# Two expert mixtures after a causal filter: tables, weight loads and one release moved at the start of the second mixture

## The chip, the core and the metric

The kernel runs on one core of one Trainium2 chip. The metric is device time in microseconds (us) of one execution; the median of three runs is compared. The core's engines are TensorE (PE, matrix products), VectorE (DVE), ScalarE (ACT), GpSimd (POOL) and SyncE (SP, which here only issues transfers). They run their own instruction streams and meet through semaphores.

## The reference

The input is 14336 rows of 192 numbers. A softmax-weighted causal filter over 7 positions comes first, then two mixtures of eight experts. Each mixture sends a row to one expert, which is chosen by the largest of eight logits; the first adds its result to the row and lets some rows skip, the second replaces the row.

```python
# first mixture: rows with x @ w_skip > 0
h = np.maximum(xc[mask] @ w1[e], 0.0)
y[mask] = gate_w[mask, None] * (h @ w2[e])
out[do_compute] = xc + y
...
# second mixture: every row
logits = x @ w_gate + modality_bias[modality_id]
h = np.maximum(x[mask] @ w1[e], 0.0)
out[mask] = gate_w[mask, None] * (h @ w2[e])
```

w1 of an expert is 192 x 1024, w2 is 1024 x 192, both float32 (786,432 bytes each).

## The kernel before

The filter stage routes each row and scatters it into `buckets` in the chip's memory, one region for each expert of each mixture. A mixture then works through units of 256 rows (`UNIT`) of one expert; a run of units with the same expert is a segment. The second mixture (`last` is true, `layer` is 1) has 57 units, and it is where the change is.

**One unit.** SP loads the rows into `ahead` two units early. ACT copies their high part into `split`, POOL subtracts to get the low part (`split_rows`). PE transposes them into `p_xt` (lines 1165 to 1168), ACT copies that to `xt`. PE then does the up products: 8 slices `f` of the hidden layer, five products each, in pairs (40 products, line 1176). After each pair ACT writes the high part `hid_hi` (line 1298, with the ReLU) and DVE the low part `hid_lo` (line 1425, `hidden(g, b)` for pair b = 0 to 3). PE does the down products (lines 1185 and 1189) into `p_y`, with `hid_lo` of pair b needed from slice 2b on (the semaphore `lo_done`). DVE's `finish(g)` multiplies `p_y` by the gate and writes `y_out` (lines 1404 to 1419); it first waits until the output of the unit before has been stored (`sent_done`). Its end raises `y_read`, on which wait PE's next down products (`p_y` is free), SP's load of the next gates and row numbers (`keep`), and POOL's two stores into `out` (line 385).

**The start of the second mixture** is written out by hand and overlaps the end of the first. Two early units, 0 and 1, have fixed places, so that they can start before the tables of the mixture are known. The tables are small DVE operations on one partition:

- `table_counts`: units of each expert (lines 314 to 330).
- `table_segs`: expert and first unit of each segment (lines 337 to 355). Its end raises `segs_known`, on which the loops of all engines depend.
- `table_steps` and `table_rows`: the row number of every unit, over 69 x 9 elements (lines 365, 366 and 373 to 375). Their end raises `tables_done`, after which SP can load the rows of unit 3.

Between them stand the last routing of the first mixture (`end.route`, `end.dest`) and the early units' `hidden` and `finish`. A `memset` of `valid` (line 1454) stands behind `end.dest`, since `end.route` writes `valid` and a later product reads it; this memset also gives PE the first `y_read`, for `p_y` after the first mixture. SP meanwhile clears tails of the buckets, loads `kept`, waits for `segs_known`, reads three table values into registers, loads the second expert's weights into `stage` (`load_weights`, four transfers), waits for `tables_done`, and loads unit 3's rows into `ahead` (line 1072). The order on DVE is

```python
hidden(0, 3)
table_counts(dve, 1)
dve.wait_ge(sent_done_of[0], (units_of_first[dve] + 1) * 16 * SUBS)
finish(0)
table_segs(dve, 1)
```

PE's order for an early unit is the up products, a wait for `y_read`, the down products with the transposes of the next unit among them (`turn`: ahead of slice 4 for unit 0, slice 6 for unit 1). From unit 2 on the transposes stand between up and down products. PE reads the row tables of the segments only ahead of unit 2.

Of the kernel before, what the change touches and what calls it, by code (L numbers as in the profile page):

```python
# [15 lines left out]
def conv_two_moes(nc, x, weight, w_skip, w_gate1, modality, w_gate2, bias2, w1, w2, w2_t, out):  # L16
# [17 lines left out]
    CL = 2 * E  # L34
# [21 lines left out]
    with ctx:  # L56
        def sb(name, shape, dt=F32):
            return ctx.enter_context(nc.sbuf_tensor(name, shape, dt))
# [62 lines left out]
        seg_w = [sb(f"seg_w{i}", [1, SEGS], I32) for i in range(2)]  # L121
# [5 lines left out]
        early_f = sb("early_f", [1, 2, 2])  # L127
# [29 lines left out]
        valid = sb("valid", [P, SUBS])  # L157
# [118 lines left out]

        def load_weights(sp, n):

            up = w1[bass.ds(n, 1), :, :] if not isinstance(n, int) else w1[n:n + 1, :, :]
            dn = w2[bass.ds(n, 1), :, :] if not isinstance(n, int) else w2[n:n + 1, :, :]  # L280
            sp.dma_start(stage[:, 0:F], up[0, 0:DA, :]).then_inc(w_loaded, 16)
            sp.dma_start(stage[0:DB, F:2 * F], up[0, DA:D, :]).then_inc(w_loaded, 16)
            sp.dma_start(stage[DB:2 * DB, F:2 * F], up[0, DA:D, :]).then_inc(w_loaded, 16)
            sp.dma_start(stage[:, 2 * F:].rearrange("p (f d) -> p f d", d=D),
                         dn[0, :, :].rearrange("(f p) d -> p f d", p=P)).then_inc(w_loaded, 16)

# [9 lines left out]
        def know_tails(dve, layer):  # L296
            c0 = layer * E
            nc.vector.tensor_copy(tails[layer][:, :], carry[0:1, c0:c0 + E]).then_inc(tails_known[layer], 1)
# [58 lines left out]
        def table_steps(dve, layer):  # L357

            def link(ins):
                table_link(dve, layer, ins)  # L360

            step_all = tabf[:, 3, 0:E + 1]
            wide = [1, MAXU, E + 1]
            unit_w = unit_no[:, :].unsqueeze(2).to_broadcast(wide)
            link(nc.vector.tensor_tensor(unit_t[:, :, :], unit_w, firsts.unsqueeze(1).to_broadcast(wide), ALU.is_ge))
            link(nc.vector.tensor_tensor(unit_t[:, :, :], unit_t[:, :, :], step_all.unsqueeze(1).to_broadcast(wide), ALU.mult))

        def table_rows(dve, layer):

            def link(ins):  # L370
                table_link(dve, layer, ins)

            link(nc.vector.tensor_reduce(unit_s[:, 0, :], unit_t[:, :, :], AX.X, ALU.add))
            link(nc.vector.scalar_tensor_tensor(unit_s[:, 1, :], unit_no[:, :], float(UNIT), unit_s[:, 0, :], ALU.mult, ALU.add))
            nc.vector.tensor_copy(unit_row[layer][:, EARLY[layer]:], unit_s[:, 1, :]).then_inc(tables_done[layer], 1)

        def table_units(dve, layer):

            table_segs(dve, layer)
            table_steps(dve, layer)  # L380
            table_rows(dve, layer)

        def store_rows(pool, place, src, to, sent):
            for t in range(SUBS):
# [544 lines left out]
        def mixture(layer, end=None):  # L929
            last = layer == 1  # L930
# [18 lines left out]
            y_read = y_read_of[layer]  # L949
# [34 lines left out]
            def sync(sp):  # L984
# [78 lines left out]
                pairs, before_it = counts(sp)  # L1063
                segs = sp.value_load(n_segs[layer][0:1, 0:1], min_val=2, max_val=E)
                if last:
                    load_weights(sp, sp.value_load(seg_w[layer][0:1, 1:2], min_val=0, max_val=CL - 1))
                    sp.wait_ge(tails_rest, 16 * 3)
                    sp.wait_ge(tails_act, 16 * 4)
                sp.wait_ge(tables_done[layer], 1)
                src = rows_of(EARLY[layer] + 1)  # L1070
                sp.wait_ge(split_done, EARLY[layer] + 1)
                sp.dma_start(ahead[:, :, :], src).then_inc(ahead_loaded, 16)
                if not last:
                    sp.wait_ge(w_hi, HI_PIECES)
                    sp.wait_ge(w_lo, LO_PIECES)
                    sp.wait_ge(w_lo2, LO2_PIECES)
                    load_weights(sp, sp.value_load(seg_w[layer][0:1, 1:2], min_val=0, max_val=CL - 1))
# [320 lines left out]
            def vector(dve):  # L1398
                def finish(g):

                    dve.wait_ge(kept_loaded, (g + 1) * 16)
                    if last:
                        dve.wait_ge(sent_done, (g + 1) * 16 * SUBS)
                        nc.vector.tensor_scalar(idx1[:, :], kept[:, :, TOK], -1.0, None, ALU.add)
                    else:

                        nc.vector.tensor_copy(rows1[:, :, GATE:ROW], kept[:, :, GATE:ROW])
                    gate = [kept[:, t, GATE:GATE + 1] for t in range(SUBS)]
                    for t in range(SUBS):
                        dve.wait_ge(y_ready, g * SUBS + (t + 1))  # L1410
                        if last:
                            ins = nc.vector.tensor_scalar(y_lo[:, t, 0:D], p_y[:, t, D:2 * D], gate[t], None, ALU.mult)  # L1412
                        else:
                            ins = nc.vector.scalar_tensor_tensor(y_lo[:, t, :], p_y[:, t, COLS:2 * COLS], gate[t], kept[:, t, 0:COLS], ALU.mult, ALU.add)
                        ins.then_inc(dve_chain, 1)
                    for t in range(SUBS):
                        dve.wait_ge(dve_chain, t + 1)
                        to = y_out[:, t, :] if last else rows1[:, t, 0:COLS]
                        ins = nc.vector.scalar_tensor_tensor(to, p_y[:, t, 0:COLS], gate[t], y_lo[:, t, 0:COLS], ALU.mult, ALU.add)  # L1419
                    ins.then_inc(y_read, 1)  # L1420
                    dve.sem_clear(dve_chain)

                def hidden(g, b):
                    dve.wait_ge(hi_done, g * NB + (b + 1))
                    nc.vector.scalar_tensor_tensor(hid_lo[:, 2 * b:2 * b + 2, :], p_h[:, b % HB, :].rearrange("p (f c) -> p f c", f=2),  # L1425
                                                   0.0, hid_hi[:, 2 * b:2 * b + 2, :].bitcast(F32), ALU.max, ALU.subtract)\
                      .then_inc(lo_done, 1)

                def split_rows(g):

                    dve.wait_ge(rows_hi_done, g + 1)
                    nc.vector.tensor_tensor(split[:, :, D + DB:2 * D], ahead[:, :, 0:DA], split[:, :, 0:DA].bitcast(F32), ALU.subtract)
                    nc.vector.tensor_tensor(split[:, :, D:D + DB], ahead[:, :, DA:D], split[:, :, DA:D].bitcast(F32), ALU.subtract)\
                      .then_inc(split_done, 1)

                def unit(g, n, k, slot, first):
                    for b in range(NB):
                        hidden(g, b)
                    if not last:
                        route(g)  # L1440
                    if first:
                        for q in range(N_UP):
                            dve.wait_ge(w_hi, (n + 1) * HI_PIECES + (q + 1))
                            split_lo(dve, nc.vector, 1 - slot, q, w_lo)
                    if not last:
                        dest(g)
                    finish(g)

                if last:
                    end.route(dve)  # L1450
                    hidden(0, 0)
                    hidden(0, 1)
                    end.dest(dve)
                    nc.vector.memset(valid[:, :], 0.0).then_inc(y_read, 1)  # L1454
                    know_tails(dve, 1)
                    hidden(0, 2)
                    hidden(0, 3)
                    table_counts(dve, 1)
                    dve.wait_ge(sent_done_of[0], (units_of_first[dve] + 1) * 16 * SUBS)
                    passed(dve)  # L1460
                    finish(0)
                    table_segs(dve, 1)
                    hidden(1, 0)
                    hidden(1, 1)
                    table_steps(dve, 1)
                    hidden(1, 2)
                    hidden(1, 3)
                    table_rows(dve, 1)
                    finish(1)
                elif EARLY[0]:  # L1470
                    nc.vector.memset(valid[:, :], 0.0).then_inc(y_read, 1)
                    split_rows(0)
                    table_counts(dve, 0)
                    for b in range(NB):
                        hidden(0, b)
                    table_units(dve, 0)
                    route(0)
                    dest(0)
                    finish(0)
                else:  # L1480
                    nc.vector.memset(valid[:, :], 0.0).then_inc(y_read, 1)
                dve.wait_ge(segs_known[layer], 1)
                pairs, before_it = counts(dve)
                segments(dve, pairs, before_it, unit)
# [69 lines left out]
```

## Time and profile before

| | us |
|---|---|
| median of 3 runs | 1146.4 |
| lowest and highest | 1143.15, 1146.57 |
| the profiled execution's own time | 1145.66 |
| its span, first to last instruction | 1143.9 |
| PE busy in it | 1082.0 (95%) |
| DVE busy | 666.3 (58%) |

The second mixture's up products begin near 562 us. Times in the rows are counted from the span's start. A row of a timeline gives the start, the time that it and its repeats took, the engine, the line and the tiles (output first), and in brackets how long the engine stood idle before it and what ended that.

### The profile page before, as it was taken

What the parts mean: (1) busy time and instruction counts of PE and PEld (TensorE: products, weight loads), DVE (VectorE), ACT (ScalarE), POOL (GpSimd) and SP (SyncE); (2) the same over time, 40 slices, a digit from 0 to 9 for tenths busy, and PEclk for the clock granted to TensorE, in tenths of its full rate; (3) what the DMA queues carried; (4) which work ended last, traced back from release to release, by engine and by line L of the source; (5) the groups of instructions that cost most, each with busy time, mean ns of one, the idle gap of its engine ahead of it and who ended that gap; (6) DMA issues with size and microseconds to landing.
All of it is one profiled execution on the core that took longest, in us unless ns stands there. A gap on an engine that the chain in (4) does not pass through costs nothing.

```text
span 1143.9 us, 26599 instructions
## 1 busy us (share of the span) xinstructions
PE 1082.0 (95%) x8405; PEld 1052.4 (92%) x8406; DVE 666.3 (58%) x1951; ACT 458.9 (40%) x864; POOL 467.8 (41%) x584
## 2 busy tenths in 40 slices
PE   5899996699999999999999999999999999999995
PEld 5778884699999999999999999999999999999995
DVE  4577878378777688688764444444444444444444
ACT  2444442154545355445343333333333333333333
POOL 5477777434243334343343333323322333323324
PEclk9899998699999999999999999999999999999998
DMA  5756753544242432441253111111111111111110
GB/s 152 186 161 174 203 156 114 144 123 120 61 116 60 129 104 60 129 115 52 72 145 107 43 43 37 41 43 39 43 39 42 43 42 36 43 43 42 40 39 23
DMA packets 85369, 97.28 MB, mean 85 GB/s; under 512 B 26706, under 2 KB 76198, under 8 KB 85330
## 3 DMA queue, kind: packets, MB, share of 16 engines
q1 hardware_dynamic: 68714, 67.08, 22.2%
q0 software_dynamic: 15072, 28.47, 7.8%
q10 hardware_dynamic: 1544, 1.26, 0.3%
q8 instruction: 17, 0.28, 0.1%
q14 instruction: 22, 0.18, 0.1%
HBM read 64.59 MB, written 33.96 MB: 86 GB/s over the span
## 4 chain that ended last, share of the span: by engine, by line
PE 84%; DVE 5%; issue 4%; POOL 3%; DMA 3%; ACT 1%; SPq 0%; DVEq 0%; ACTq 0%; POOLq 0%
PE banks L1176 37%; PE banks L1189 23%; PE banks L1185 11%; POOL buckets L535 2%; DVE valid L1367 2%; PE banks L563 2%; PE banks L1168 1%; DMA stage<-in_w 1%; PE banks L561 1%; PE banks L1165 1%; PE banks L1166 1%; PE banks L246 1%; PE banks L245 1%; PE banks L588 1%; PE banks L575 1%
## 5 line engine op out<-in xcount | busy, mean ns | idle before, releaser
L1176 PE MATMUL banks<-xt,w_up 128*128 128x256 f32 x3600 | 451.8, 284 | 3.8 <-issue 2.5
L1176 PEld LDWEIGHTS banks<-xt,w_up 128*128 128x128 f32 x3600 | 448.0, 191 | 5.6 <-issue 5.6
L1189 PE MATMUL banks<-w_dn,hid_hi 128*128 128x384 f32 (+1 forms) x1440 | 437.2, 367 | 2.3 <-DVE valid L1454 1.3
L1298 ACT ACTIVATE hid_hi<-banks 128x512 fp32r<-128x512 f32 x360 | 214.7, 597 | 493.5 <-PE banks L1176 493.5
L1185 PE MATMUL banks<-w_dn,hid_lo 128*128 128x192 f32 (+1 forms) x1440 | 357.7, 256 | 0.0
L1425 DVE SCALAR_TENSOR_TENSOR hid_lo<-banks,hid_hi 128x512 fp32r<-128x512 f32 x360 | 245.0, 690 | 165.4 <-ACT hid_hi L1298 161.3
L1185 PEld LDWEIGHTS banks<-w_dn,hid_lo 128*128 128x128 f32 x1440 | 275.6, 192 | 0.0
L1189 PEld LDWEIGHTS banks<-w_dn,hid_hi 128*128 128x128 f32 x1440 | 271.8, 189 | 2.7 <-DVE valid L1454 1.5
L385 POOL DMA_INDIRECT out<-y_both,idx x114 | 112.1, 983 | 242.5 <-DVE y_both L1419 207.2
L1096 POOL TENSOR_TENSOR split<-ahead,split 128x256 fp32r<-128x256 f32 x91 | 62.7, 690 | 264.8 <-ACT split L1287 264.8
L1412 DVE TENSOR_SCALAR y_both<-banks,kept 128x192 f32<-128x192 f32 x114 | 42.3, 413 | 179.7 <-PE banks L1189 179.7
L535 POOL DMA_INDIRECT buckets<-rows,idx x96 | 91.2, 950 | 45.4 <-issue 27.0
L385 POOL DMA_INDIRECT buckets<-sent,idx x66 | 65.0, 985 | 95.4 <-DVE idx L1394 85.3
L1283 ACT ACTIVATE xt<-banks 128x768 fp32r<-128x768 f32 x91 | 73.6, 809 | 11.2 <-PE banks L1168 11.2
L1165 PE MATMUL banks<-ident_r,split 128*128 128x128 f32 x182 | 42.2, 239 | 15.0 <-POOL split L1097 10.1
L1287 ACT ACTIVATE split<-ahead 128x384 fp32r<-128x384 f32 x92 | 47.9, 521 | 19.8 <-DMA ahead<-buckets 19.8
L1168 PE MATMUL banks<-ident_r,split 128*128 128x128 f32 x182 | 45.7, 251 | 0.0
L226 POOL TENSOR_TENSOR w_dn<-stage,w_dn 128x384 fp32r<-128x384 f32 x44 | 44.1, 1045 | 2.0 <-ACT w_dn L222 1.9
L1166 PE MATMUL banks<-ident_r,split 128*128 128x128 f32 x182 | 43.6, 240 | 0.0
L586 PE MATMUL banks<-gates_r,xt 128*112 128x36 f32 x128 | 42.0, 328 | 0.3 <-DVE xt L812 0.3
L1419 DVE SCALAR_TENSOR_TENSOR y_both<-banks,kept,y_both 128x192 f32<-128x192 f32 x114 | 41.8, 409 | 0.0
L563 PE MATMUL banks<-x_in,band 118*112 118x192 f32 x192 | 41.6, 341 | 0.0
(218 smaller groups left out, 1135.1 us busy)
## 6 DMA issues: line engine op xcount, KB each, us to landing
ahead<-buckets SPq DMA_DIRECT2D x92, 202.0 KB, 2.4
x_in<-in_x SPq DMA_DIRECT2D x16, 672.0 KB
stage<-in_w SPq DMA_DIRECT2D x11, 768.0 KB
kept<-buckets SPq DMA_DIRECT2D x33, 202.0 KB, 2.4
stage<-in_w SPq DMA_DIRECT2D x11, 512.0 KB
stage<-in_w SPq DMA_DIRECT2D x22, 256.0 KB
w_turned<-in_w_t SPq DMA_DIRECT2D x8, 512.0 KB, 6.6
buckets<-empty SPq DMA_DIRECT2D x14, 202.0 KB, 3.0
```

Source lines behind the costliest of these rows:

```text
L385: pool.indirect_dma_start(out=to, out_offset=bass.IndirectOffsetOnAxis(ap=place[:, t:t + 1], axis=0), in_=src[:, t, :], in_offset=None, bo ...
L535: pool.indirect_dma_start(out=buckets, out_offset=bass.IndirectOffsetOnAxis(ap=idx[:, SLOTS[i], t:t + 1], axis=0), in_=rows_of_group(i)[:, ...
L563: mm = nc.tensor.matmul(o, band[:, head, :], x_in[0:KP, k % 2, :, cols], start=True, stop=True)
L1096: nc.gpsimd.tensor_tensor(split[:, :, D + DB:2 * D], ahead[:, :, 0:DA], split[:, :, 0:DA].bitcast(F32), ALU.subtract)
L1166: nc.tensor.matmul(p_xt[:, UNIT + o:UNIT + o + P], split[:, t, D + DB:2 * D], ident_r[:, :], start=True, stop=True, is_transpose=True)
L1168: mm = nc.tensor.matmul(p_xt[:, 2 * UNIT + o:2 * UNIT + o + P], split[:, t, DA:DA + 2 * DB], ident_r[:, :], start=True, stop=True, is_tran ...
L1176: mm = nc.tensor.matmul(o, w_up[:, slot, w, f * P:(f + 1) * P], xt[:, a * UNIT:(a + 1) * UNIT], start=(m == 0), stop=(m == len(terms) - 1))
L1185: nc.tensor.matmul(p_y[:, t, 0:COLS], hid_lo[:, f, c], w_dn[:, slot, f, 0, 0:COLS], start=False, stop=False)
L1189: mm = nc.tensor.matmul(p_y[:, t, 0:2 * COLS], hid_hi[:, f, c], w_dn[:, slot, f, :, 0:COLS], start=(f == 0), stop=(f == FT - 1))
L1283: nc.scalar.activation(xt[:, :], p_xt[:, 0:3 * UNIT].bitcast(F32), ACT.Copy).then_inc(xt_read, 1)
L1298: nc.scalar.activation(hid_hi[:, 2 * b:2 * b + 2, :], p_h[:, b % HB, :].rearrange("p (f c) -> p f c", f=2), ACT.Relu).then_inc(hi_done, 1)
L1425: nc.vector.scalar_tensor_tensor(hid_lo[:, 2 * b:2 * b + 2, :], p_h[:, b % HB, :].rearrange("p (f c) -> p f c", f=2), 0.0, hid_hi[:, 2 * b ...
```

## The change

Three things move at the start of the second mixture; no other arithmetic is changed.

1. The memset that raises the first `y_read` stands ahead of `end.route`, and writes `early_f`, a small tile that nobody needs any more, instead of `valid`.
2. On DVE `table_segs` stands ahead of `finish(0)`, and `table_rows` directly behind `table_steps`, ahead of `hidden(1, 2)` and `hidden(1, 3)`.
3. SP's `load_weights` is cut in two. The w1 part (three transfers) stays where it was, the w2 part (one transfer) goes behind the load of unit 3's rows. For all other segments and for the first mixture the order is as it was.

```diff
         def load_weights(sp, n):
+            load_up(sp, n)
+            load_down(sp, n)
+
+        def load_up(sp, n):
...
             sp.dma_start(stage[:, 0:F], up[0, 0:DA, :]).then_inc(w_loaded, 16)
             sp.dma_start(stage[0:DB, F:2 * F], up[0, DA:D, :]).then_inc(w_loaded, 16)
             sp.dma_start(stage[DB:2 * DB, F:2 * F], up[0, DA:D, :]).then_inc(w_loaded, 16)
+
+        def load_down(sp, n):
...
             sp.dma_start(stage[:, 2 * F:].rearrange("p (f d) -> p f d", d=D),
                          dn[0, :, :].rearrange("(f p) d -> p f d", p=P)).then_inc(w_loaded, 16)
...
                 if last:
-                    load_weights(sp, sp.value_load(seg_w[layer][0:1, 1:2], min_val=0, max_val=CL - 1))
+                    second = sp.value_load(seg_w[layer][0:1, 1:2], min_val=0, max_val=CL - 1)
+                    load_up(sp, second)
                     sp.wait_ge(tails_rest, 16 * 3)
                     sp.wait_ge(tails_act, 16 * 4)
                 sp.wait_ge(tables_done[layer], 1)
                 src = rows_of(EARLY[layer] + 1)
                 sp.wait_ge(split_done, EARLY[layer] + 1)
                 sp.dma_start(ahead[:, :, :], src).then_inc(ahead_loaded, 16)
-                if not last:
+                if last:
+                    load_down(sp, second)
+                else:
...
                 if last:
+                    nc.vector.memset(early_f[:, 0, :], 0.0).then_inc(y_read, 1)
                     end.route(dve)
                     hidden(0, 0)
                     hidden(0, 1)
                     end.dest(dve)
-                    nc.vector.memset(valid[:, :], 0.0).then_inc(y_read, 1)
                     know_tails(dve, 1)
                     hidden(0, 2)
                     hidden(0, 3)
                     table_counts(dve, 1)
+                    table_segs(dve, 1)
                     dve.wait_ge(sent_done_of[0], (units_of_first[dve] + 1) * 16 * SUBS)
                     passed(dve)
                     finish(0)
-                    table_segs(dve, 1)
                     hidden(1, 0)
                     hidden(1, 1)
                     table_steps(dve, 1)
+                    table_rows(dve, 1)
                     hidden(1, 2)
                     hidden(1, 3)
-                    table_rows(dve, 1)
                     finish(1)
```

On DVE, at the end of the first mixture, the order of before is this (`place` and `idx_end` belong to `end.dest`, the double `hid_lo` rows are `hidden(0, 0)` with `hidden(0, 1)`):

```order
L1384 RECIPROCAL rows<-den 128x2
L1425 SCALAR_TENSOR_TENSOR hid_lo<-banks,hid_hi 128x512 x2
L1389 TENSOR_TENSOR place<-banks,carry 128x16
...
L1394 TENSOR_TENSOR idx_end<-dest_f,skipped 128x2
L1395 ISA
L1454 MEMSET valid 128x2
L298 CAST tails<-carry 1x8
L1425 SCALAR_TENSOR_TENSOR hid_lo<-banks,hid_hi 128x512 x2
```

The same engine of the changed kernel, from the end of the first mixture's loop:

```order
L970 COMPARE_AND_BRANCH
L1455 MEMSET early_f 1x2
L1371 REGISTER_ALU
L1372 TENSOR_SCALAR valid<-rows 128x2
...
L1389 RECIPROCAL rows<-den 128x2
L1430 SCALAR_TENSOR_TENSOR hid_lo<-banks,hid_hi 128x512 x2
L1394 TENSOR_TENSOR place<-banks,carry 128x16
```

The memset now comes before the eleven operations of `end.route`, two of `hid_lo` and the five of `end.dest`.

Further on in DVE's stream, behind `table_counts`, before (line 1404 opens a `finish`, line 337 `table_segs`, line 365 `table_steps`, line 373 `table_rows`):

```order
L1404 TENSOR_SCALAR idx<-kept 128x2
L1412 TENSOR_SCALAR y_both<-banks,kept 128x192 x2
L1419 SCALAR_TENSOR_TENSOR y_both<-banks,kept,y_both 128x192 x2
L1421 ISA
L337 CAST n_segs<-tabf 1x1
...
L355 TENSOR_SCALAR seg_start<-tabf 1x10
L1425 SCALAR_TENSOR_TENSOR hid_lo<-banks,hid_hi 128x512 x2
L365 TENSOR_TENSOR unit_all<-unit_no,tabf 1x621
L366 TENSOR_TENSOR unit_all<-unit_all,tabf 1x621
L1425 SCALAR_TENSOR_TENSOR hid_lo<-banks,hid_hi 128x512 x2
L373 TENSOR_REDUCE unit_s<-unit_all 1x69
```

The same place of the changed kernel, where line 1409 opens `finish`, line 345 `table_segs`, line 373 `table_steps` and line 381 `table_rows`:

```order
L345 CAST n_segs<-tabf 1x1
...
L363 TENSOR_SCALAR seg_start<-tabf 1x10
L1465 ISA
L1409 TENSOR_SCALAR idx<-kept 128x2
L1417 TENSOR_SCALAR y_both<-banks,kept 128x192 x2
L1424 SCALAR_TENSOR_TENSOR y_both<-banks,kept,y_both 128x192 x2
L1426 ISA
L1430 SCALAR_TENSOR_TENSOR hid_lo<-banks,hid_hi 128x512 x2
L373 TENSOR_TENSOR unit_all<-unit_no,tabf 1x621
L374 TENSOR_TENSOR unit_all<-unit_all,tabf 1x621
L381 TENSOR_REDUCE unit_s<-unit_all 1x69
```

The eleven operations of `table_segs` went ahead of `finish(0)`, and the three of `table_rows` ahead of the last two of `hid_lo`.

SP's stream, from the load of `kept` for unit 1, before:

```order
L1017 DMA kept<-buckets 128x2x2
...
L281 DMA stage<-in_w 128x1024
L282 ISA
L282 DMA stage<-in_w 64x1024
L283 DMA stage<-in_w 64x1024
L284 DMA stage<-in_w 128x8x192
L986 TENSOR_LOAD unit_row
L986 ISA x2
L1072 ISA
L1072 DMA ahead<-buckets 128x404
```

And in the changed kernel:

```order
L1019 DMA kept<-buckets 128x2x2
...
L285 DMA stage<-in_w 128x1024
L286 ISA
L286 DMA stage<-in_w 64x1024
L287 DMA stage<-in_w 64x1024
L988 TENSOR_LOAD unit_row
L988 ISA x2
L1075 ISA
L1075 DMA ahead<-buckets 128x404
L292 DMA stage<-in_w 128x8x192
```

Only the w2 transfer changed its place: it is now behind unit 3's rows.

## Rows read from the trace of the kernel before

**Rows 1.** Waits, PE, 560 to 1143 us: total, times, longest

```profile
core 0 of [0], span 1143.9 us
...
PE banks L1189 <- DVE valid L1454: 1.3, 1, 1.3
PE banks L1189 <- DVE hid_lo L1425: 1.0, 1, 1.0
PE banks L1176 <- issue: 0.7, 1, 0.7
PE banks L1165 <- POOL split L1097: 0.5, 1, 0.5
```

**Rows 2.** Timeline of PE, 555 to 610 us

```profile
568.36 0.45 PE L1189 MATMUL banks<-w_dn,hid_hi 128*128 128x384 f32 x1 [1.29 <-DVE valid L1454]
...
578.37 0.34 PE L1189 MATMUL banks<-w_dn,hid_hi 128*128 128x384 f32 x1
...
584.32 5.05 PE L1176 MATMUL banks<-xt,w_up 128*128 128x256 f32 x40 [0.66 <-issue]
...
591.62 0.44 PE L1189 MATMUL banks<-w_dn,hid_hi 128*128 128x384 f32 x1 [1.01 <-DVE hid_lo L1425]
...
596.32 4.96 PE L1176 MATMUL banks<-xt,w_up 128*128 128x256 f32 x40
...
601.58 0.41 PE L1189 MATMUL banks<-w_dn,hid_hi 128*128 128x384 f32 x1
```

**Rows 3.** Timeline of DVE, 550 to 610 us

```profile
566.21 1.29 DVE L1425 SCALAR_TENSOR_TENSOR hid_lo<-banks,hid_hi 128x512 fp32r<-128x512 f32 x2 [0.32 <-DVE rows L1384]
...
571.91 0.16 DVE L330 TENSOR_TENSOR_SCAN tabf<-tabf,zeros 1x8 f32<-1x8 f32 x1
572.38 0.17 DVE L1404 TENSOR_SCALAR idx<-kept 128x2 int32<-128x2 f32 x1 [0.31 <-DVE tabf L330]
573.49 0.74 DVE L1412 TENSOR_SCALAR y_both<-banks,kept 128x192 f32<-128x192 f32 x2 [0.94 <-PE banks L1189]
...
574.80 0.13 DVE L337 CAST n_segs<-tabf 1x1 int32<-1x1 f32 x1
...
576.44 1.27 DVE L1425 SCALAR_TENSOR_TENSOR hid_lo<-banks,hid_hi 128x512 fp32r<-128x512 f32 x2
577.64 0.78 DVE L365 TENSOR_TENSOR unit_all<-unit_no,tabf 1x621 f32<-1x621 f32 x1
...
579.29 1.29 DVE L1425 SCALAR_TENSOR_TENSOR hid_lo<-banks,hid_hi 128x512 fp32r<-128x512 f32 x2
580.49 0.78 DVE L373 TENSOR_REDUCE unit_s<-unit_all 1x69 f32<-1x621 f32 x1
...
581.56 0.18 DVE L375 CAST unit_row<-unit_s 1x69 int32<-1x69 f32 x1
587.62 0.17 DVE L1404 TENSOR_SCALAR idx<-kept 128x2 int32<-128x2 f32 x1 [5.88 <-DMA out<-y_both,idx]
```

**Rows 4.** Timeline of SP's queue, 545 to 625 us

```profile
575.09 0.60 SPq L1017 DMA_DIRECT2D kept<-buckets  x1
578.62 0.36 SPq L281 DMA_DIRECT2D stage<-in_w  x1
...
582.58 0.35 SPq L1072 DMA_DIRECT2D ahead<-buckets  x1
```

**Rows 5.** Timeline of ACT, 555 to 615 us

```profile
588.07 0.53 ACT L1287 ACTIVATE split<-ahead 128x384 fp32r<-128x384 f32 x1 [4.79 <-DMA ahead<-buckets]
```

**Rows 6.** Timeline of POOL, 555 to 615 us

```profile
581.65 0.97 POOL L385 DMA_INDIRECT out<-y_both,idx  x1 [0.30 <-issue]
```

**Rows 7.** Transfers by queue in 580:584, 584:585, 586:587 us: packets, MB, share

```profile
q1 hardware_dynamic: 404, 1.07, 93.5%
...
q0 software_dynamic: 35, 0.07, 25.6%
...
q0 software_dynamic: 48, 0.10, 30.7%
```

More of the change, by code:

```diff
@@ L277, in load_weights @@
         def load_weights(sp, n):
+            load_up(sp, n)
+            load_down(sp, n)
+        def load_up(sp, n):
             up = w1[bass.ds(n, 1), :, :] if not isinstance(n, int) else w1[n:n + 1, :, :]
-            dn = w2[bass.ds(n, 1), :, :] if not isinstance(n, int) else w2[n:n + 1, :, :]
             sp.dma_start(stage[:, 0:F], up[0, 0:DA, :]).then_inc(w_loaded, 16)
@@ L283, in load_weights @@
             sp.dma_start(stage[DB:2 * DB, F:2 * F], up[0, DA:D, :]).then_inc(w_loaded, 16)
+        def load_down(sp, n):
+            dn = w2[bass.ds(n, 1), :, :] if not isinstance(n, int) else w2[n:n + 1, :, :]
             sp.dma_start(stage[:, 2 * F:].rearrange("p (f d) -> p f d", d=D),
@@ L375, in table_rows @@
             nc.vector.tensor_copy(unit_row[layer][:, EARLY[layer]:], unit_s[:, 1, :]).then_inc(tables_done[layer], 1)
[L377 to L381, printed above, removed]
         def store_rows(pool, place, src, to, sent):
@@ L1475, in vector @@
                         hidden(0, b)
-                    table_units(dve, 0)
+                    table_segs(dve, 0)
+                    table_steps(dve, 0)
+                    table_rows(dve, 0)
                     route(0)
```

## The prediction

> **What bounds the kernel now.** I began with PE's waits from the start of the second mixture to the end of the program, since PE is busy in 95% of the span. There are four, and only four, worth a row [rows 1]: 1.3 us behind the memset of line 1454, 0.7 us of its own register work, 0.5 us for POOL's split and 1.0 us for a `hid_lo`. Together 3.5 us, all of them ahead of 592 us. So whatever the change does well, it can give at most these 3.5 us, and the 0.7 us is untouched: 2.8 us. PE's timeline gives their places [rows 2]. The down products of unit 0 start at 568.36, held by the memset. Those of unit 1 start at 578.37, and unit 2's up products at 584.32. Unit 2's down products start only at 591.62, which is 7.30 us after its up products; in the next unit the same distance is 601.58 - 596.32 = 5.26. Unit 2 therefore loses 2.04 us, more than the two rows of waits say (1.5), because some of it is slower single steps.
>
> Then I followed the 2.04 us back on DVE [rows 3]. DVE stood idle for 5.88 us before `finish(1)` at 587.62, waiting for a store into `out`, the second store of unit 0, which POOL had issued at 581.65 [rows 6]. From 587.62 to PE's start at 591.62 are 4.0 us: finish, register loads, one `hid_lo`. ACT waited beside it, for unit 3's rows in `ahead`, until 588.07 [rows 5]; these were asked for at 582.58 [rows 4]. Both transfers were on the road while the weights came in (issued from 578.62 [rows 4]). The transfers by queue show the order: from 580 to 584 SP's queue q1 alone moved 1.07 MB, which is the w1 part (131,072 + 2 x 65,536 numbers, 1.05 MB); POOL's queue q0 then moved one store at 584 to 585 and a second at 586 to 587 [rows 7].
>
> **The memset.** It costs DVE the same wherever it stands, and its tile is free. PE's first down products need then only the first `hid_lo`, which is ready after half of the pair that starts at 566.21 with 1.29 us, at 566.9, just as the up products end (568.36 - 1.29 = 567.07) [rows 2, 3]. The second `hid_lo` (567.5) is needed two slices later, the third as now. Gain 1.3 us. Bounds: 0 if another wait takes its place, 1.3 if not; I take 1.3, since the next `hid_lo` needed is in time in each case.
>
> **table_segs ahead of finish(0).** It lasts from 574.80 to 576.44, 1.64 us [rows 3]. `table_counts` ends at 572.07 as before, since it hangs on `end.dest`. So `table_segs` runs 572.1 to 573.75, and `finish(0)` starts after its 0.31 us of waits at about 574.05 [rows 3]. Its products are ready by 572.2 (573.49 less 1.3), so nothing holds it, and it ends at about 575.5 instead of 574.8. Queued behind it are `hidden(1, 0)`, and through `y_read` PE's down products of unit 1, SP's `keep` and POOL's stores. PE asks at 578.37 - 1.3 = 577.1: covered by 1.6 us. POOL is still waiting for its split then: covered. SP is not covered: `kept` goes out at 575.7 instead of 575.09 [rows 4]. Behind it SP loads registers, which took 578.62 - 576.5 = 2.1 us from the end of `table_segs`, a little behind 576.44,; now `segs_known` is long there, and they follow `kept` (575.7 + 0.6 + 2.0). The weights are thus asked for at 578.3, only 0.3 us earlier. Cost to PE nothing, gain nothing by itself.
>
> **table_rows ahead of hidden(1, 2).** `hidden(1, 0)` and `(1, 1)` run 575.5 to 576.7 (1.2 us for two, 576.44 to 577.64). `table_steps` takes 579.29 - 577.64 = 1.65 and `table_rows` 581.74 - 580.49 = 1.25 [rows 3], so the third low part starts at 576.7 + 2.9 = 579.55 and is there at 580.25. PE needs it after four slices: four of the eight slices take half of 4.75 us (the 5.95 us from 578.37 to 584.32, less 0.7 for registers and an estimated 0.5 for the transposes, from the 5.26 of unit 3 less its up products' spacing) [rows 1, 2]. So it is wanted at 577.1 + 2.4 = 579.45. **New wait 0.8 us.** The fourth low part (580.9) is needed at 581.4: in time. In return `tables_done` comes at 579.6 instead of 581.74. Bounds: 0.4 us (POOL and ACT leave DVE a little quicker) to 1.5.
>
> PE then starts unit 2 at 584.32 - 1.3 + 0.8 = 583.8, and its down products could start at 583.8 + 5.26 = 589.1.
>
> **What unit 2 waits for then.** From 589.1 the 4.0 us back give the latest moment at which the store may land without cost: 585.1, against 587.6 now. The stores are issued about 1.3 us earlier, at 580.3 for the second: POOL's split stands behind ACT's copy, which stands behind `hidden(1, 1)` and `(1, 2)` on ACT, and these follow PE. Of the traffic: up to the end of the w1 part all remains as it is, some 0.3 us earlier, to 583.6 or so. Before, the first store went at 584 to 585, then mostly w2, then the second store [rows 7]. Now unit 3's rows (0.2 MB, issued near 580.9, since SP is through with three transfers at 580.1 and reads one register value) stand there in SP's queue, and w2 (0.79 MB) behind them. At the 0.27 MB per us of [rows 7] that is 0.75 us in place of up to 2.0. The second store should land between 584.7 (the first goes as soon as it is ready, among the w1 parts) and 586.3 (see the first rival). I take 585.5: 0.4 us late. Unit 3's rows come near 585.5 too, against 588.07; their copy may come 588.07 - (591.62 - 589.1) = 585.55 at the latest by today's distances, so they cost little. w2 arrives as late as today, near 588: ACT asks for the weights only after unit 2's hidden parts, beyond 590.
>
> The sum on the span: -1.3 + 0.8 - 2.04 + 0.4 = **-2.1 us**. From then on PE has no wait of a row's size until the end [rows 1], so all of it stays. The profiled execution took 1145.66 with a span of 1143.9; less 2.1 is 1143.6. The median of the runs is 0.7 above the profiled one, so I predict **1144.3 us**.
>
> A rule of the Trainium skill speaks to the two stores. "DMA: Bandwidth & Descriptors", section Queues, rings and completion order, says that each DMA engine goes round between the queues that have work, and switches only between packets. By it a store waits for the packet in hand of SP's queue, whatever stands further back. The order w1, store, w2, store agrees with that [rows 7]. By the rule alone it is the kind of packet between the stores that matters, which would be unit 3's rows now, and the sum is as above; if it is still a packet of weights, the first rival holds.
>
> **The rivals.**
> - *The store only moves with its issue.* It lands 1.3 us earlier, at 586.3, since each store still waits for its turn as long as now (from 581.65 to 587.6). Then unit 2 is 1.2 us late: -1.3 + 0.8 - 2.04 + 1.2 = -1.3, and 1145.1 us. For it speaks that q0 moved nothing up to 584 though the first store had been issued before 581.65 [rows 6, 7]; against it that the w2 part is no longer in between.
> - *The transfers don't come earlier at all.* The DMA engines are filled until near 588 either way, and 587.6 stays. Then only -1.3 + 0.8 is left at unit 1's end, and even that is swallowed, since unit 2's down products wait for the same 591.6: no change, 1146.4 us.
> - *Slower: the store lands behind w2.* The stream of weights has the same bytes and ends near 587.7, and w2 issued at 581.4 could catch up with the second store, if this comes later than I think (POOL's split stretched by DVE's long table operations). It would land near 588.4: 591.6 + 0.8, and 1147.2 us. It decides from 587.6 on: each us of landing beyond it is a us lost. Against it: the store is issued near 580.3, w2 only near 581.4.
> - *The memset doesn't do what it should.* If `p_y` were not the only thing PE waited for at 567, the gain moves to another wait; the later 2.0 us remain governed by the store, so the end is the same as of the forecast, only with the store as the single cause: -1.6 us, 1144.8.
>
> **How the numbers follow.** The forecast (-1.7 to -2.6 us) 0.52, the first rival 0.23, the second 0.12, the third 0.08, the fourth 0.05. A measurement of this kernel tells no change from about 0.3%, which is 3.4 us. No case reaches 3.4 us, since even all waits together are 2.8. What is left for the outer verdicts is the scatter of the runs (1143.15 to 1146.57, itself 0.3%) and effects of the program's placement which no row shows: faster 0.13, within 0.3% 0.81, slower 0.06. The range takes the cases from -2.8 to +0.8 (1143.6 to 1147.2) and moves down by the runs' scatter, since the lowest run lay 3.2 below the median: 1141.9 to 1147.0.
>
> **What the changed profile would show.** The wait behind the memset gone; a new one of about 0.8 us for `hid_lo` in unit 1's down products, ahead of slice 4; `finish(0)` ending near 575.5; the w1 loads near 578.3 and unit 3's rows near 580.9, 1.7 us earlier; `finish(1)` starting near 585.5; unit 2's down products near 589.5. Wrong I would be if the store still lands at 587, if the third `hid_lo` comes later than 580.3, or if a wait appears behind 592 us, where there is none now: at the split of the weights, whose last part is asked for about 1 us later.

## The result, and the profile after

| | before | changed |
|---|---|---|
| median (10 runs each) | 1146.33 us | 1141.88 us |
| lowest, highest | 1141.87, 1150.1 | 1139.95, 1143.52 |
| profiled execution, its time | 1145.66 us | 1142.08 us |
| its span | 1143.9 us | 1140.4 us |

The ratio is 0.9962, with a 95% interval of 0.9949 to 0.9976: 4.4 us faster (2.8 to 5.8), where 2.1 were forecast. A second sample of the changed kernel (last experiments) gave 0.9971 (0.9956 to 0.9986), 3.3 us (1.6 to 5.0). The first is just over the 0.3% that I had called the limit of a measurement, the second just under it.

PE's waits of the changed kernel from 555 us to the end, in total, times, longest, answer to [rows 1]:

```profile
PE banks L1194 <- DVE hid_lo L1430: 1.0, 1, 1.0
PE banks L1181 <- issue: 0.5, 1, 0.5
```

The wait behind the memset is gone, and both of unit 2's; the wait for a `hid_lo` is a new one, of the same length as the one that went. PE's timeline (line 1194 is the down products, 1181 the up products) shows where, and answers to [rows 2]:

```profile
564.86 1.44 PE L1181 MATMUL banks<-xt,w_up 128*128 128x256 f32 x10
566.14 0.33 PE L1194 MATMUL banks<-w_dn,hid_hi 128*128 128x384 f32 x1
...
576.03 0.34 PE L1194 MATMUL banks<-w_dn,hid_hi 128*128 128x384 f32 x1
...
579.52 0.45 PE L1194 MATMUL banks<-w_dn,hid_hi 128*128 128x384 f32 x1 [1.04 <-DVE hid_lo L1430]
...
583.11 5.06 PE L1181 MATMUL banks<-xt,w_up 128*128 128x256 f32 x40 [0.51 <-issue]
...
588.47 0.41 PE L1194 MATMUL banks<-w_dn,hid_hi 128*128 128x384 f32 x1
...
593.13 4.95 PE L1181 MATMUL banks<-xt,w_up 128*128 128x256 f32 x40
```

To compare executions I count from the start of unit 0's up products (561.95 before, 561.18 here) to that of unit 3's (596.32 and 593.13), and call it **the stretch**: 34.37 us before, 31.95 now. The 2.42 us between them are 1.45 at unit 0 (6.41 to 4.96 from up to down products), 1.94 at unit 2 (7.30 to 5.36), less 1.13 at unit 1 (5.95 to 7.08), and 0.16 in small differences. The other 1.1 us between the two spans is not in the stretch: 0.77 lies ahead of it, 0.31 behind.

DVE's timeline answers to [rows 3]. Line 345 is `table_segs`, 1409 opens `finish`, 373 and 374 are `table_steps`, 381 to 383 `table_rows`:

```profile
563.13 0.06 DVE L1455 MEMSET early_f<- 1x2 f32 x1
...
571.05 0.14 DVE L345 CAST n_segs<-tabf 1x1 int32<-1x1 f32 x1
...
572.89 0.17 DVE L1409 TENSOR_SCALAR idx<-kept 128x2 int32<-128x2 f32 x1
...
576.29 1.28 DVE L374 TENSOR_TENSOR unit_all<-unit_all,tabf 1x621 f32<-1x621 f32 x1
577.60 0.79 DVE L381 TENSOR_REDUCE unit_s<-unit_all 1x69 f32<-1x621 f32 x1
...
578.79 1.27 DVE L1430 SCALAR_TENSOR_TENSOR hid_lo<-banks,hid_hi 128x512 fp32r<-128x512 f32 x2
584.10 0.17 DVE L1409 TENSOR_SCALAR idx<-kept 128x2 int32<-128x2 f32 x1 [4.04 <-DMA out<-y_both,idx]
```

`finish(1)`, which waits for the second store into `out`, starts 22.92 us after unit 0's up products; before it was 25.67 [rows 3]. Line 374 took 1.28 us, where its like of before (line 366) took 0.80.

SP's queue answers to [rows 4], and the stores of POOL to [rows 6]:

```profile
577.04 0.36 SPq L285 DMA_DIRECT2D stage<-in_w  x1
...
579.86 0.34 SPq L1075 DMA_DIRECT2D ahead<-buckets  x1
580.30 0.45 SPq L292 DMA_DIRECT2D stage<-in_w  x1
```

```profile
579.32 0.98 POOL L387 DMA_INDIRECT out<-y_both,idx  x1 [0.30 <-issue]
```

The transfers by queue from 581 to 582, 582 to 583 and 583 to 584 us (packets, MB, share) answer to [rows 7]: POOL's queue q0 moves the 96 packets of its two stores in three neighbouring microseconds. Before, the first 48 went between 584 and 586 and the second 48 between 586 and 587, 47 of them behind 586.5: in the microsecond from 585.5 to 586.5 q0 moved 4 packets and q1 441, though the second store had been issued at 581.65.

```profile
q0 software_dynamic: 26, 0.07, 28.1%
...
q0 software_dynamic: 45, 0.09, 30.5%
...
q0 software_dynamic: 25, 0.04, 10.8%
```

### The profile page after: what moved, and what is told of

The parts are those of the page before. It is cut to its first block, busy times and chain, and to the rows that moved or that the text cites. A ratio compares the mean times of both kernels' runs of the same rounds, so it can differ in the third digit from the quotient of the medians.

```text
span 1140.4 us, 26598 instructions
## 1 busy us (share of the span) xinstructions
PE 1080.1 (95%) x8405; PEld 1051.1 (92%) x8406; DVE 666.8 (58%) x1951; ACT 459.1 (40%) x864; POOL 468.0 (41%) x584
## 4 chain that ended last, share of the span: by engine, by line
PE 84%; DVE 5%; issue 4%; POOL 3%; DMA 2%; ACT 1%; SPq 0%; ACTq 0%; POOLq 0%; DVEq 0%
PE banks L1181 37%; PE banks L1194 23%; PE banks L1190 11%; POOL buckets L537 2%; DVE valid L1372 2%; PE banks L565 2%; PE banks L1173 1%; DMA stage<-in_w 1%; PE banks L1171 1%; PE banks L563 1%; PE banks L1170 1%; PE banks L246 1%; PE banks L245 1%; PE banks L590 1%; PE banks L577 1%
```

## The experiments

In each row the stretch is read from PE's timeline of its one profiled execution; "landing" is the start of `finish(1)`, counted from unit 0's up products; "unit 2" is the distance from its up to its down products (5.3 without a wait). The last column tells whether the granted clock fell in unit 2's down products. The ratio is to the kernel before on the same chip.

| kernel | ratio (95%) | stretch | landing | unit 2 | clock in unit 2 |
|---|---|---|---|---|---|
| before, profile of the start | | 34.37 | 25.67 | 7.30 | 1.00 |
| e10, before again | 1.0011 (0.9992 to 1.0031) | 37.47 | 27.19 | 8.89 | fell to 0.50 |
| e1, tile alone | 0.9997 (0.9982 to 1.0011) | 36.83 | 26.57 | 8.55 | fell to 0.50 |
| e2, part 1 | 0.9998 (0.9983 to 1.0014) | 34.49 | 24.22 | 7.24 | fell to 0.50 |
| e3, part 2 | 0.9995 (0.9978 to 1.0012) | 34.48 | 25.78 | 7.27 | 1.00 |
| e4, part 3 | 0.9979 (0.9966 to 0.9993) | 32.08 | 23.32 | 5.35 | 1.00 |
| e5, parts 1 and 2 | 0.9985 (0.9971 to 0.9999) | 33.77 | 25.07 | 7.20 | 1.00 |
| e12, parts 1 and 3 | 0.9957 (0.9941 to 0.9973) | 31.41 | 22.71 | 5.90 | 1.00 |
| all parts | 0.9962 (0.9949 to 0.9976) | 31.95 | 22.92 | 5.36 | 1.00 |
| e11, all parts again | 0.9971 (0.9956 to 0.9986) | 33.63 | 24.93 | 7.57 | 1.00 |
| e6, table_rows back | 0.9968 (0.9955 to 0.9980) | 31.05 | 22.35 | 5.70 | 1.00 |
| e7, low parts first | 0.9968 (0.9952 to 0.9984) | 31.24 | 22.25 | 5.35 | 1.00 |
| e8, and weights last | 0.9993 (0.9979 to 1.0007) | 31.10 | 20.96 | 5.35 | 1.00 |
| e9, before with filler | 0.9998 (0.9983 to 1.0012) | 34.48 | 25.78 | 7.22 | 1.00 |

**The parts one by one.** e1 is the kernel before with another tile under the memset:

```diff
-                    nc.vector.memset(valid[:, :], 0.0).then_inc(y_read, 1)
+                    nc.vector.memset(early_f[:, 0, :], 0.0).then_inc(y_read, 1)
```

> The kernel before with one thing changed: the memset stays in its place and writes early_f (1 x 2) instead of valid (128 x 2). The order on every engine is that of before. Main theory (the gain is made between unit 0's and unit 3's up products): nothing changes; those 34.37 us stay within 0.1, the ratio within 0.15% of 1. Rival (part of the 4.4 us between the medians is the smaller tile, or scatter that favours any new program): the ratio falls to 0.998 or lower with the 34.37 us unchanged.

The ratio is 0.9997 (0.9982 to 1.0011), so neither the tile nor being a new program is worth anything that the times can tell. But the stretch was 36.83 and not 34.37, with the same order on every engine: one order of transfers has no one stretch.

e2 is the memset ahead of `end.route`, nothing else:

```diff
+                    nc.vector.memset(early_f[:, 0, :], 0.0).then_inc(y_read, 1)
                     end.route(dve)
...
-                    nc.vector.memset(valid[:, :], 0.0).then_inc(y_read, 1)
```

> The kernel before with part 1 alone: memset of early_f ahead of end.route. Main theory: PE's wait of 1.3 us behind the memset is gone and nothing stalls in unit 1, so unit 2's up products start 1.4 us earlier; the stores are issued 1.3 us earlier and the weights about 0.9, so the second store lands about 1.2 us earlier, and the stretch from unit 0's to unit 3's up products falls from 34.37 to about 33.2; ratio 0.9990. Rival (the landing is set by the whole stream of weights and does not move with the issue): PE's gain is eaten at unit 2, the stretch stays above 34.0 and the ratio is 1.000.

PE won its 1.45 us at unit 0, the landing came 1.45 us earlier (1.2 expected), and yet the stretch was 34.49, because unit 2's down products then ran 1.57 us longer (6.27 instead of 4.70 us to unit 3's up products). There the granted clock was half (below). So the rival's numbers came (a stretch above 34.0, a ratio of 1.000), but not its reason: the landing did move with the issue. The median did not move: 0.9998. The 1.2 us expected lie within its interval, so the time neither confirms nor refutes.

e3 is part 2 alone:

```diff
                     table_counts(dve, 1)
+                    table_segs(dve, 1)
...
                     finish(0)
-                    table_segs(dve, 1)
...
                     table_steps(dve, 1)
+                    table_rows(dve, 1)
                     hidden(1, 2)
                     hidden(1, 3)
-                    table_rows(dve, 1)
```

> The kernel before with part 2 alone: table_segs ahead of finish(0), table_rows directly behind table_steps. Main theory: finish(0) ends 0.7 us later than before, PE wants the third low part only at 580.8 and has it at 580.3, so no new wait in unit 1; weights 0.3 us earlier, unit 3's rows still behind all four weight transfers, asked for near 581.7 instead of 582.6. The second store lands within 0.4 us of before: stretch 34.0 to 34.4, ratio 0.9997. Rival (an earlier request of unit 3's rows alone is what frees unit 2): stretch below 33.4.

Nearly as expected: unit 3's rows are asked for 1.0 us earlier, behind the weights, and the landing stays. PE has a new wait of 0.2 us in unit 1, where I expected none.

e4 is part 3 alone:

```diff
-                    load_weights(sp, sp.value_load(seg_w[layer][0:1, 1:2], min_val=0, max_val=CL - 1))
+                    second = sp.value_load(seg_w[layer][0:1, 1:2], min_val=0, max_val=CL - 1)
+                    load_up(sp, second)
...
                 sp.dma_start(ahead[:, :, :], src).then_inc(ahead_loaded, 16)
+                if last:
+                    load_down(sp, second)
```

> The kernel before with part 3 alone: w2 behind unit 3's rows. These are asked for at 582.6 as before, w2 at 583.1 instead of 580.4. Main theory (what comes between the two stores decides): the second store lands near 585.7 instead of 587.6, unit 2's down products start 1.9 us earlier; stretch about 32.5, ratio 0.9983. Rival (the store moves only with its issue, which is unchanged here): stretch 34.2 or more, ratio 1.000.

This is the clearest single run. The stores were issued as before (18.42 and 19.72 us after unit 0's up products, before 18.41 and 19.70), and the second landed at 23.32 instead of 25.67. The rows of the second store and of `finish(1)`:

```profile
580.64 0.97 POOL L393 DMA_INDIRECT out<-y_both,idx  x1 [0.30 <-issue]
```

```profile
584.24 0.17 DVE L1415 TENSOR_SCALAR idx<-kept 128x2 int32<-128x2 f32 x1 [3.51 <-DMA out<-y_both,idx]
```

The rival, that the store moves only with its issue, falls here. PE's waits from 555 us on:

```profile
PE banks L1200 <- DVE valid L1465: 1.3, 1, 1.3
PE banks L1187 <- issue: 0.3, 1, 0.3
```

Only the memset's wait and 0.3 us of register work are left; unit 2 waits for nothing. The ratio is clear of 1.

e5 and e12 each leave one part out. e5, the changed kernel with part 3 undone:

```diff
-                    load_up(sp, second)
+                    load_weights(sp, second)
...
-                if last:
-                    load_down(sp, second)
-                else:
+                if not last:
```

> The changed kernel with part 3 undone: all four weight transfers ahead of unit 3's rows. Main theory (w2 between or in front of the second store and the rows is what unit 2 waits for): the second store lands near 23.9 us after unit 0's up products begin instead of 22.9, unit 2's down products wait for it, and the stretch from unit 0's to unit 3's up products is about 32.6 us against 31.95; ratio to before 0.9975. If the granted clock falls to 0.50 behind that wait, as it did in the memset-only run, 1.5 us come on top. Rival (memset and table order give everything): stretch 32.0, ratio 0.996.

The landing went from 22.92 to 25.07 and the stretch from 31.95 to 33.77: 1.8 us, where I expected 0.65. But a second profile of the whole change (e11, below) had 24.93 and 33.63, so this difference between two single profiles shows nothing of part 3 by itself, and the intervals of the ratios (0.9971 to 0.9999, against 0.9949 to 0.9976) overlap.

e12 has the memset and the split weights, and the tables in their old order:

> Parts 1 and 3 without part 2 (the tables in their old order). Main theory: PE gains the 1.4 us at unit 0 and has no wait in unit 1; segs_known comes with finish(0) as in the memset-only run, unit 3's rows are asked for near 20.0 us after unit 0's up products, the second store lands near 22.9: stretch 31.2 to 31.5, as fast as the changed kernel or 0.5 us faster, so that part 2 is worth nothing here. Rival (the earlier tables are needed to have unit 3's rows in time): a wait for POOL's split in unit 2 and a stretch above 32.0.

As expected: without part 2 the kernel is as fast (0.9957 against 0.9962; the intervals overlap widely), with a shorter stretch. No gain of part 2 beside the others can be seen. Beside e2, e12 is also the strongest evidence on the times for part 3: added to the memset, it took the ratio from 0.9998 (0.9983 to 1.0014) to 0.9957 (0.9941 to 0.9973), and the intervals do not overlap (each ratio is to the kernel before on its own chip). What the memset adds to part 3 (0.9979 to 0.9957) is within the intervals.

**The new wait in unit 1.** e6 puts table_rows back behind `hidden(1, 3)`, e7 orders the low parts by when PE wants them:

```diff
                     hidden(1, 0)
                     hidden(1, 1)
+                    hidden(1, 2)
                     table_steps(dve, 1)
-                    table_rows(dve, 1)
-                    hidden(1, 2)
                     hidden(1, 3)
+                    table_rows(dve, 1)
```

> The changed kernel with table_rows back behind hidden(1, 3). Main theory: the wait of 1.0 us in unit 1's down products is the price of table_rows and goes; unit 2's up products start 1.0 us earlier, unit 3's rows are asked for 1.1 us later (near 19.8 us after unit 0's up products), the second store lands at 22.9 as before, so unit 2's down products are held by it at 26.9 instead of 27.3: stretch 31.5, ratio to before 0.996. Rival (unit 3's rows are then what is late): stretch 32.0 or more.

> The changed kernel with the order hidden(1, 0), (1, 1), (1, 2), table_steps, hidden(1, 3), table_rows. Main theory: all four low parts are in time, so the 1.0 us wait in unit 1 goes; table_rows ends about 0.8 us later; what is left is the landing of the second store at 22.9: stretch 31.5, like the run with table_rows alone moved back. Rival (hidden(1, 2) now waits for ACT and pushes the tables out, and unit 3's rows with them): stretch above 31.9.

In both the wait of 1.04 us is gone (e7 has 0.6 us more of register work ahead of unit 2 instead), and the stretch is 31.05 and 31.24, shorter than the 31.5 expected, since the second store landed at 22.35 and 22.25. The medians (1141.44 and 1141.3) are within the scatter of the changed kernel's. By one profile each the order is better than the change's by 0.7 to 0.9 us, which the times can't resolve.

**How far the weights may go.** e8 is e7 with all of the weights behind unit 3's rows:

```diff
-                    load_up(sp, second)
...
-                    load_down(sp, second)
+                    load_weights(sp, second)
```

> The same order on DVE, and both parts of the weights behind unit 3's rows. Main theory: the second store no longer meets the weights, lands within 3 us of its issue (near 21.3), unit 3's rows near 22; PE has no wait at all from unit 0 to unit 3, stretch 30.9, 1 us less than the changed kernel, ratio to before about 0.995. The weights are asked for near 19.6 to 21.3 and there near 28, when ACT wants them. Rival (the weights are then late for ACT, whose copies hold unit 3's hidden parts): a wait of 1 us or more in unit 3, time not below the changed kernel's.

The store lands at 20.96, and PE has no wait up to unit 3. But the time is back at 0.9993. PE's waits show where it went, with the timeline of ACT below them:

```profile
PE banks L1169 <- DVE y_both L1423: 1.4, 1, 1.4
PE banks L1180 <- issue: 0.9, 1, 0.9
```

```profile
594.14 0.53 ACT L1291 ACTIVATE split<-ahead 128x384 fp32r<-128x384 f32 x1 [2.78 <-DMA ahead<-buckets]
```

Now unit 4's rows, asked for at 589.31, stand behind the weights in SP's queue. ACT's copies of the weights stand behind that copy, DVE's `finish` behind those, and PE waits 1.4 us in unit 3 (6.92 us from up to down products, 5.24 in e7). The rival had the consequence right and the cause only in part: it is unit 4's rows that ACT waited for. The rest of the 2.9 us between the ratios of e7 and e8 I can't place from one profile each; the part ahead of the stretch was 563.81 us in e8's, the longest of all.

**Again the same programs, and the clock.** e10 and e11 are the two kernels unchanged:

> The kernel before, unchanged, as one of the kernels compared: what two samples of the same program differ by, and one more look at unit 2. Both theories: ratio within 0.15% of 1; stretch 34.4 if the clock stays at 1.00 in unit 2, 36 to 37 if it falls.

> The changed kernel, unchanged, once more, on the same chip as the other three. Main theory: stretch 31.9 again, never a fall of the clock in unit 2, ratio 0.9962 to 0.998. Rival (the first comparison was a lucky pair of samples): ratio above 0.9985, which is what the 2.4 us of the two profiles alone would give.

Two samples of the kernel before differ by 0.11%, within the interval. The stretch in e10 was 37.47 us. From PE's waits and the windows of e10 (PE, PEld, DVE, ACT, POOL busy; then the granted clock, the DMA share, GB/s):

```profile
PE banks L1165 <- POOL split L1097: 1.9, 1, 1.9
PE banks L1189 <- DVE valid L1454: 1.3, 1, 1.3
PE banks L1189 <- DVE hid_lo L1425: 1.2, 1, 1.2
PE banks L1176 <- issue: 0.6, 1, 0.6
```

```profile
588.00:590.00 2.00, 1.03 (x9) 0.83 (x7) 1.13 (x5) 0.52 (x1) 0.15 (x1) 1.00 0.02 7
590.00:592.00 2.00, 0.70 (x6) 0.56 (x6) 0.34 (x2) 0.89 (x2) 1.79 (x3) 1.00 0.00 0
592.00:594.00 2.00, 1.13 (x7) 1.13 (x8) 1.88 (x4) 2.00 (x5) 1.10 (x2) 0.93 0.58 153
594.00:596.00 2.00, 2.00 (x9) 2.00 (x9) 1.78 (x4) 2.00 (x5) 1.52 (x2) 0.50 0.20 54
596.00:598.00 2.00, 2.00 (x13) 2.00 (x12) 2.00 (x3) 2.00 (x5) 1.06 (x2) 0.72 0.36 84
```

PE was busy for less than half of 588 to 594 (1.03 + 0.70 + 1.13 of 6 us), at a granted clock of 1.00 up to 592. Its clock then fell to 0.50, which is 1.2 GHz, for some 3 us, and came back. The distance from unit 2's down products to unit 3's up products was 6.28 us instead of 4.70. One and the same order of transfers can thus cost 7.30 us at unit 2, or 8.89 and 1.58 more behind it.

The changed kernel has bad executions too: in e11 the second store, issued 18.34 us after unit 0's up products, landed at 24.93, and unit 2 took 7.57 us. The store, `finish(1)` and PE's waits:

```profile
577.77 0.97 POOL L387 DMA_INDIRECT out<-y_both,idx  x1 [0.30 <-issue]
```

```profile
584.36 0.17 DVE L1409 TENSOR_SCALAR idx<-kept 128x2 int32<-128x2 f32 x1 [6.46 <-DMA out<-y_both,idx]
```

```profile
PE banks L1194 <- DVE hid_lo L1430: 2.3, 2, 1.7
PE banks L1181 <- issue: 0.4, 1, 0.4
```

So the stretch of 31.9 that I expected did not come back. Unit 3's rows had come in time (ACT copied them at 22.49), only the store was late: its packets moved from 581.4 to 584.4, 17, 29 and 2 in a microsecond, among 361, 410 and 173 of SP's queue. The clock did not fall, as I had expected, and the ratio, 0.9971, is in the range of the main theory.

From its issue to `finish(1)` the second store took 5.97 to 7.47 us in the seven profiles with w2 ahead of unit 3's rows (before, e1, e2, e3, e5, e9, e10), 3.60 to 4.78 in five of the six with w2 behind them (all parts, e4, e6, e7, e12) but 6.59 in e11, and 2.43 in e8, where no weights were on the road. This measure leaves out when the store was issued, and so it shows the effect of part 3 best, and also that it can fail in one execution.

e9 fills part of the wait with products that nobody reads:

```diff
+                    if last and first and slot == 0:
+                        with pe.If(g < 3):
+                            for _ in range(14):
+                                nc.tensor.matmul(p_r[:, 0:2 * P], ones[:, :], ones[:, :].unsqueeze(1).to_broadcast([P, 2, P]), start=True, stop=True)
                     pe.wait_ge(y_read, g + 1)
```

> The kernel before, and in unit 2 alone 14 small bf16 products of 256 columns behind the up products, into a region of PSUM that the second mixture does not use. They compute nothing that is read; they keep PE busy for about 1.5 of the 2 to 3 us that it stands still there. Theory of the clock (where unit 2's waits grow, the granted clock falls to 0.50 for some 3 us and 1.5 us more are lost, in some executions): the wait stays, the clock is 1.00 from 588 to 600, the distance from unit 2's down products to unit 3's up products is 4.7, and the median lies 0.5 to 1.5 us below the kernel before's. Rival (the clock falls are rare, and the median does not know them): ratio 1.000 or above, since the branch and the products cost their time.

The clock stayed at 1.00 in its profile, but the median did not fall: 0.9998. In this profile unit 2 took 7.22 us, where other kernels kept their clock without any filler (e3, e5), so it proves nothing for the filler. If two executions in three lost 1.6 us to the clock, as the profiles of before, e1 and e10 have it, the gain would be 0.09%, less than the interval. Not settled.

## Why the prediction was right, and where it was short

- **Memset, 1.3 us.** Right in the profiles: 1.45 at unit 0. There is no other wait in its place. DVE's way from `end.route` to the first `hid_lo` was also 0.3 us shorter, without the idle 0.32 us of [rows 3], which I had not asked about.
- **table_segs costs PE nothing.** Right. `finish(0)` started at 11.71 us of the stretch (10.43 before), and PE asked for it at 14.85. SP issued the weights 0.8 us earlier than before on the stretch's clock, not 0.3, because everything on DVE from `end.route` on was 0.3 to 0.4 us earlier and `kept` went out at 13.38, not 13.8.
- **table_rows, a new wait of 0.8 us.** Right in place and kind; 1.04 in size in the first profile and 0.61 in e11. In the first, line 374 ran while POOL split unit 2's rows, and took 1.28 us; in e11 it took the 0.80 that the sum had counted on, from the same program. e6 and e7 show that the wait goes with the order.
- **Unit 2, 2.04 less 0.4 us.** It gave 1.94; the store landed at 22.92 where I had 23.55 (585.5 less 561.95), inside my latest harmless moment of 23.15. In e11 it was 24.93: what I took for one value between two bounds is a spread from one execution to the next. The good agreement of the first profile is in part luck; with e11's in its place the stretch would have been 0.74 us shorter than before, and not 2.42.
- **The rule of the Trainium skill** on the engines' turns ("DMA: Bandwidth & Descriptors", Queues, rings and completion order) is neither borne out nor refuted. With the issue times unchanged, e4 moved the landing 2.35 us, by nothing but what stood in the other queue. But if the second store, issued at 581.65, was ready, turns at each packet that the profile counts would not have given q0 4 packets against 441 from 585.5 to 586.5 before, and the prediction's words that the order of before "agrees with that" say too much. How many of the profile's packets make one turn, and when the store's own were ready, no view shows.
- **The sum.** For the two profiles it is right: -2.1 predicted, -2.42 in the stretch. For the times it is too small: -4.4 and -3.3, and 2.1 lies in the interval of the second alone. The step that failed is the sentence "No case reaches 3.4 us, since even all waits together are 2.8". It does not fit the prediction's own numbers: unit 2 lost 2.04 us and not the 1.5 of the rows of waits, so that with the memset's 1.3 the bound was 3.3. And it read the waits of one execution as those of the kernel. In three profiles with the order of before (the first, e1, e10) the stretch was 34.37, 36.83 and 37.47, 36.2 on average; e3 and e9, which leave the stores and weights in that order, had 34.48 each, and with them the average is 35.5. In two of the changed kernel it was 31.95 and 33.63, 32.8 on average. The difference is 3.4 or 2.7 us, as one counts. So longer landings, and the clock that falls behind some of them (1.6 us in two of the three), are the likely source of what the sum lacked. That they are the whole of it is not shown. The whole spans of the same five profiles (three and two) differ by 5.6 us on average, and of that 1.8 lie ahead of the stretch and 0.4 behind it, where the change does nothing. How often each happens in unprofiled runs stays open; e9 could not tell it.
- **Chances and range.** The median, 1141.88, lies on the low edge of the range (1141.9), and I gave "faster by over 0.3%" 0.13. The best case of the prediction itself was 1143.6; the lowest 1.7 us of the range were an allowance for scatter, and only that allowance reaches down to the first median. The second sample's 3.3 us less than 1146.4 would be 1143.1.
- **Against each other.** The parts don't add. Parts 1 and 2 without part 3 give 0.9985, part 3 alone 0.9979, parts 1 and 3 0.9957. Of the steps from one variant to another only that from e2 to e12, part 3 beside part 1, is clear of noise. That the memset's 1.4 us are kept only where the store does not hold unit 2 is read from the profiles; the times of e2, e4 and e12 fit it, but do not prove it.

## What to carry to other kernels

Where a small store or load is waited for while a large load is on the road, look at what stands in the other queue between them: one transfer behind the small ones instead of ahead was the only part here whose gain alone was clear of the noise (0.9979); the two reorderings on DVE alone gave 0.9998 and 0.9995. Don't push it behind everything either; the next small load then stands behind it. And sum waits over several profiled executions when they hang on transfers: one profile gave 2.0 us for a wait that was 3.3 and 3.6 in the next two of the same order.

## What the hardware showed unexpectedly

- Behind unit 2's wait, in which PE was idle for most of 2 to 4 us, the granted clock went to 0.50 for about 3 us in three profiles and cost 1.6 us more (e1, e2, e10). It fell in both with unit 2 at 8.55 us or more, in one (e2, 7.24) of the five without filler at 7.2 to 7.6, and in none below 6. e11 had the longer gap of the five (7.57) and kept its clock, so the length of the gap alone does not tell; what does is open.
- The part of the kernel ahead of the second mixture, which no variant touched, took from 558.5 to 563.8 us in 14 profiled executions (e6 and e8). A difference of 3 us between two spans says nothing unless it is located.
- When an operation on 621 numbers on one partition of DVE met POOL's split of 256 columns, the one that started second took longer, and the first did not. In seven profiles POOL was first, by 0.04 to 0.13 us (all parts, e2, e5, e6, e7, e8, e12): DVE took 1.21 to 1.29 us instead of 0.80, POOL 0.68 or 0.69. In six DVE was first, by 0.07 to 0.12 (before, e1, e4, e9, e10, e11): DVE took 0.80, POOL 1.23 to 1.27. In e3 POOL started 0.34 behind and took 1.02. The same program did both (all parts, e11), so a tenth of a microsecond decides here which engine pays half a microsecond.
